# Splitting q flat on 128 partitions and spreading it with transfers, and GpSimd's prefetch work moved between fold and normalisation

**Trace summary.** How to read it: one execution, slowest core, us unless ns; L and a number is a source line. 1 busy time by engine, 2 the same in 40 slices (tenths; PEclk the granted TensorE clock), 3 DMA queues, 4 the chain that set the end, 5 groups by cost and what they waited for, 6 DMA issues and landing times.

```text
span 1009.9 us, 15142 instructions
## 1 busy us (share of the span) xinstructions
PE 993.9 (98%) x5742; PEld 920.7 (91%) x5742; DVE 667.3 (66%) x1061; ACT 466.8 (46%) x964; POOL 270.1 (27%) x264
## 2 busy tenths in 40 slices
PE   8999999989999999999999999999999999999998
PEld 7999999888999999999999999998898899889887
DVE  7888888769877644446544458788776555664453
ACT  7999999944433432114232126544443223332232
POOL 3668688964640000000000042234100100000000
PEclk9999999999999999999999999999999999999999
DMA  6555445538878585545555543766776555475432
GB/s 148 118 120 129 118 120 124 174 101 329 313 270 322 203 320 224 214 188 198 212 224 190 188 177 137 250 235 251 265 281 250 178 188 206 157 250 193 185 122 104
DMA packets 95575, 201.33 MB, mean 199 GB/s; under 512 B 62096, under 2 KB 72336, under 8 KB 82576
## 3 DMA queue, kind: packets, MB, share of 16 engines
q1 hardware_dynamic: 94448, 200.11, 57.1%
q10 hardware_dynamic: 1056, 0.26, 0.1%
HBM read 139.46 MB, written 56.17 MB: 194 GB/s over the span
## 4 chain that ended last, share of the span: by engine, by line
PE 74%; DVE 1%; issue 0%
PE ps_h L1051 40%; PE ps_y L1097 20%; PE ps_y L1078 14%; DVE Wh L1552 0%; DVE X L1756 0%; DVE kept L1520 0%; DVE y_sb L1775 0%; DVE X L1539 0%; DVE val L1539 0%
## 5 line engine op out<-in xcount | busy, mean ns | idle before, releaser
L1051 PE MATMUL ps_h<-xs_hi,Wh 128*128 128x384 f32 x1680 | 431.5, 337 | 4.2 <-DVE Wh L1552 1.3
L1051 PEld LDWEIGHTS ps_h<-xs_hi,Wh 128*128 128x128 f32 x1680 | 302.9, 188 | 28.4 <-DVE Wh L1552 2.9
L1097 PE MATMUL ps_y<-Wo,u_hi 128*128 128x512 f32 x576 | 179.1, 392 | 0.0
L1051 PE MATMUL ps_h<-xs_lo_t,Wh 128*128 128x384 f32 x480 | 161.4, 336 | 0.0
L1078 PE MATMUL ps_y<-u_hi,Wo 128*128 128x512 f32 (+1 forms) x576 | 143.8, 336 | 0.1
L1319 ACT ACTIVATE X<-X 128x768 f32<-128x768 f32 x84 | 70.8, 843 | 151.2 <-DVE X L1535 115.7
L1051 PE MATMUL ps_h<-xs_lo_b,Wh 128*128 128x384 f32 x360 | 120.8, 335 | 0.0
L1291 ACT ACTIVATE kept<-ps_h 128x384 f32<-128x384 f32 x60 | 29.1, 485 | 195.9 <-PE ps_h L1051 195.9
L1097 PEld LDWEIGHTS ps_y<-Wo,u_hi 128*128 128x128 f32 x576 | 105.8, 188 | 12.0
L1097 PE MATMUL ps_y<-Wo,u_lo 128*128 128x512 f32 x288 | 114.2, 397 | 0.0
L1078 PEld LDWEIGHTS ps_y<-u_hi,Wo 128*128 128x128 f32 x576 | 101.1, 188 | 7.2 <-issue 0.4
(11 more groups left out here) (102 smaller groups left out, 1671.0 us busy)
## 6 DMA issues: line engine op xcount, KB each, us to landing
Wh<-wh_kept SPq DMA_DIRECT2D x40, 1792.0 KB, 7.3
wh_kept<-Wh SPq DMA_DIRECT2D x19, 1792.0 KB, 9.2
Wo<-wo_kept SPq DMA_DIRECT2D x28, 1024.0 KB, 6.1
wo_kept<-Wo SPq DMA_DIRECT2D x14, 1024.0 KB, 6.7
raw<-in_moe_w_out SPq DMA_DIRECT2D x14, 512.0 KB, 4.1
o_sum<-o_both SPq DMA_DIRECT2D x32, 144.0 KB, 2.5
rcp_cols<-rcp_rows SPq DMA_DIRECT2D x32, 144.0 KB, 3.4
k_nat<-in_k SPq DMA_DIRECT2D x32, 128.0 KB, 2.6
```

Source lines behind the costliest of these rows:

```text
L1051: last = pe.matmul(bank(m, b), slot[:, part, w, kt, :], moving, start=first and kt == 0 and j == 0, stop=kt == 1 and j == 2, skip_group_ch ...
L1097: last = pe.matmul(ps_y[:, t * BANK:(t + 1) * BANK], u[r % 2][:, f, toks], slot[:, part, f, :], start=first_in_chunk(r) and f == 1 and j == 0,
```

**Starting point.**

| what | before |
|---|---|
| median of 3 runs | 1011.94 us (1009.6 to 1012.62) |
| the profiled execution | 1011.69 us, span 1009.9 us |
| busy share: TensorE, VectorE, ScalarE, GpSimd | 98%, 66%, 46%, 27% |
| granted TensorE clock | 1.00 in every stretch |
| 160 to 200 us: busy TensorE, VectorE, ScalarE, GpSimd | 38.73, 32.77, 37.34, 34.91 us of 40 |
| k_nat<-in_k, 128 KB: issue to landing | 2.6 us |
| o_sum<-o_both, 144 KB: issue to landing | 2.5 us |
| the issue of two q_nat transfers at 87.03 us | 2.38 us |
| GpSimd's wait for the reciprocals before it normalises at 109.74 us | 1.85 us |

**Computes.**

```python
scores = scale * np.matmul(q, k.transpose(0, 1, 3, 2))
scores = np.where(block_i >= block_j, scores, -1000000000.0)   # blocks of 64
attn = np.exp(scores - max); attn = attn / (sum + 1e-09)
x = (attn @ v).transpose(0, 2, 1, 3).reshape(2304, 512)
# first layer: 512 -> 1536 -> 512
g = x @ w_gate
x = (g * (1.0 / (1.0 + np.exp(-g))) * (x @ w_val)) @ w_out
# second layer: 512 -> 2048 -> 512
h = x @ w_in
out = np.where(h > 0.0, h, np.exp(np.minimum(h, 0.0)) - 1.0) @ w_out2
```

**Change tried.** ScalarE writes q's hi part of pairs 1 to 15 in one activation of all 128 partitions and 512 columns into a flat buffer (`q_flat[0]`, the still unused part of `xs_hi` for T4), and VectorE writes the lo part likewise (`q_flat[1]`, the part for B22). SyncE issues four transfers within SBUF per pair, two for each part, that put the halves at their block-diagonal places in `q_hi` and `q_lo`; TensorE's scores wait for them. Pair 0 and the 64 tail positions stay as they were. GpSimd's `first_weights` and `first_x` move from after to before `normalize`; the pieces of x are shifted by one period and their order changes; T4's parts are made by ScalarE and VectorE in period 16; the sums of units 2 and 3 stand both ahead of the last fold; and VectorE's lo parts of matrices 3 to 5 are placed at other points. The diff, with the context cut:

```diff
-        X_FIRST = (B11, B21, T2, T3, T1, B22, T4)
+        X_FIRST = (B11, B21, T3, T2, T1, B22, T4)
...
+        q_flat = [xs_hi[:, x, :, :].rearrange("p k t -> p (k t)")[:, 0:FULL].rearrange("p (b q) -> p b q", q=BLOCK)
+                  for x in (T4, B22)]
         v_nat = sb("v_nat", [P, 2, QT, D], FP32, attn)
...
         qa_hi_done = sem("qa_hi_done")
+        q_spread = [sem(f"q_spread{part}") for part in range(2)]
         s_done = sem("s_done")
...
+            def spread_q(n, part):
+                if n < 1 or n >= PAIRS:
+                    return
+                if part == 0:
+                    at_least(sp, kq_hi_done, kq_hi_at["q", n])
+                    if n > 1:
+                        at_least(sp, s_done, max(s_at[i, n - 2] for i in range(NG_S)))
+                else:
+                    at_least(sp, w_out, w_at["q", n])
+                for h in range(2):
+                    sp.dma_start((q_hi, q_lo)[part][n % 2][half(h), 0:NB - 1, half(h)].bitcast(FP32), q_flat[part][half(h), :, :].bitcast(FP32))\
+                        .then_inc(q_spread[part], 16)
             def store_rcp(n):
...
                 load_v(n + 1)
+                spread_q(n + 1, 0)
+                spread_q(n + 1, 1)
                 store_rcp(n - 1)
...
             def first_x(n):
-                if n == 9:
+                if n == 10:
                     at_least(gp, x_done, 2 * KD)
...
                     x_hi(B21)
-                if n == 10:
+                if n == 11:
                     x_total(T3, 0)
                     x_lo(B11)
-                if n == 11:
+                if n == 12:
                     x_total(T2, 0)
                     x_lo(B21)
-                if n == 12:
+                    x_hi(T3)
+                if n == 13:
                     x_total(T4, 0)
                     x_hi(T2)
-                    x_hi(T3)
-                if n == 13:
+                    x_hi(T1)
+                if n == 14:
                     gp.wait_ge(x_summed, 4)
+                    x_lo(T3)
                     x_lo(T2)
-                    x_lo(T3)
-                if n == 14:
-                    x_hi(T1)
                     x_lo(T1)
+                if n == 15:
+                    gp.wait_ge(q_spread[1], 32 * (PAIRS - 1))
                     x_hi(B22)
-                if n == 15:
                     x_lo(B22)
-                    x_hi(T4)
-                    x_lo(T4)
             def next_x(r):
...
                     if n == PAIRS - 1:
-                        gp.wait_ge(w_summed, 4 * (matrices(1)[0] + 1))
+                        gp.wait_ge(w_summed, 4 * 4)
                 gp.tensor_tensor(o_sum[half(h), :], o_both[half(h), h, :], o_sum[half(h), :], ALU.add)\
...
             def period(n):
                 fold(n - 2, 0)
-                normalize(n - 2)
+                if here(n - 2):
+                    gp.wait_ge(fold_done, 2 * (n - 2) + 2)
                 first_weights(n)
                 first_x(n)
+                normalize(n - 2)
                 split_v(n + 1)
...
                 if n == PAIRS:
-                    sums(unit_at["hidden", matrices(1)[0]])
+                    sums(2)
+                    sums(3)
                 fold(n - 1, 1)
-                if n == PAIRS + 1:
-                    sums(unit_at["hidden", matrices(1)[1]])
...
                 at_least(pe, w_out, max(w_at[what, n] for what in (("k", "t", "q") if i == NG_S - 1 else ("k", "q"))))
+                if n > 0:
+                    at_least(pe, q_spread[0], 32 * n)
+                    at_least(pe, q_spread[1], 32 * n)
                 at_least(pe, p_done, s_before[i, n])
...
                 at_least(act, kq_done, kq_at["q", n])
-                kq_free(n)
+                if n > 0:
+                    at_least(act, q_spread[0], 32 * (n - 1))
+                    at_least(act, w_out, w_at["q", n - 1])
+                    act.activation(q_flat[0][:, :, :], w_cols("q", FULL).rearrange("p (b q) -> p b q", q=BLOCK),
+                                   ACT.Copy, scale=SCALE).then_inc(kq_hi_done, 1)
+                    return
...
                 if n == PAIRS:
+                    x_to_hi(T4, 0)
...
             def x_to_hi(x, k):
-                act.wait_ge(prod_done, 7 * last_of[k - 1] + X_ORDER.index(x) + 1)
-                if k < NCH:
+                if k > 0:
+                    act.wait_ge(prod_done, 7 * last_of[k - 1] + X_ORDER.index(x) + 1)
+                else:
+                    act.wait_ge(x_hi_done, 6)
+                if 0 < k < NCH:
                     at_least(act, x_done, PAIRS)
-                else:
+                elif k >= NCH:
                     at_least(act, y1_out, KD * (k - NCH + 1))
...
             def q_to_lo(n):
...
                     return
+                if n > 0:
+                    at_least(dve, kq_hi_done, kq_hi_at["q", n])
+                    at_least(dve, q_spread[1], 32 * (n - 1))
+                    dve.scalar_tensor_tensor(q_flat[1][:, :, :], w_cols("q", FULL).rearrange("p (b q) -> p b q", q=BLOCK),
+                                             SCALE, q_flat[0][:, :, :].bitcast(FP32), ALU.mult, ALU.subtract)\
+                        .then_inc(w_out, 1)
+                    return
                 for h in range(2):
...
                     take_u3(0)
+                    at_least(dve, x_split, 6)
+                    x_to_lo(T4, 0)
                 maxima(n, 5)
...
                 take_c12(1)
+                lo_part(3, 0)
+                lo_part(3, 1)
             def pair_1():
...
                 activated1(0, 1)
-                lo_part(3, 0)
                 take_u3(2)
...
                 take_c22(2)
-                lo_part(3, 1)
+                lo_part(3, 2)
                 take_c21(2)
-                lo_part(3, 2)
+                u_to_lo(0, 1)
                 take_c12(2)
-                u_to_lo(0, 1)
                 out_lo(0)
...
                 gated(1, 0)
+                take_c22(3)
                 lo_part(4, 1)
-                take_c22(3)
+                take_c21(3)
                 lo_part(4, 2)
-                take_c21(3)
-                lo_part(5, 0)
                 take_c12(3)
-                lo_part(5, 1)
-                lo_part(5, 2)
+                for i in range(3):
+                    lo_part(5, i)
             def pair1(r):
...
```

**Effect.** New time over old: 1.0158, so slower.

The changed kernel takes 1026.24 us (median of 4 runs, 1024.67 to 1028.86) beside 1010.91 us for the kernel before (4 runs). The ratio is 1.0158, with a 95% interval of 1.0142 to 1.0173: slower by about 15 us. The profiled execution took 1028.86 us, with a span of 1027.1 us and a mean granted clock of 0.992; another run of the same kernel took 1024.67 us at 0.998.

A forecast was written before the change was run, and what follows sets the result against it. The prediction took TensorE to bound attention at about 11.9 us per pair. Its terms, -2.5 (flat split) - 0.6 - 1.5 (GpSimd's places, earlier sums) + 3 (queue), were summed to nearly -2 us: 1010 us, range 1003 to 1018.

The forecast's parts named there:

- The pace before: Attention: TensorE sets the pace of about 11.9 us per pair of heads, busy 23.96 of 24 us from 36 to 60 us.
- What the flat split saves: Attention, q's parts: frees 0.6 us of ScalarE and 0.7 us of VectorE per pair, worth 2 to 3 us over fifteen pairs.
- For gaps that its modelled ends hide: Attention, TensorE: 0.2 us per pair allowed as gain, although the profile shows almost no idle time there.
- GpSimd's new places and the earlier sums: 180 to 200 us: half of TensorE's 1.2 us loss returned; 200 to 240 us: earlier weight sums return 1 to 2 us.
- The queue: SyncE in attention: four added transfers per pair at about 0.5 us cost 2 us, filling a free gap of 2.2 us.
- Slow issues: SyncE's queue: a slow issue or crowded ring uses up some half a microsecond of slack before the scores; 3 us charged.
- The way to the other side: Attention: the spread lands late in every pair, 0.6 us each, 9 us in all, making the kernel about 1019 us.

**Why the prediction was wrong.**

The main cause of the measured 15 us is the time that SyncE spends issuing transfers. Before, its issues filled 9.7 us of the 11.9 us of a pair without a slow issue. The change adds four (the spreads, which put q's halves at their places), 2.75 us together, and the queue then needs 12.4 us for each pair, more than TensorE needs (11.9 us), plus what its slow issues take. Pairs came 13.1 us apart. With q written in place again, and everything else as changed, the kernel took 1009.7 us. With four copies per pair added to that, for which TensorE never waits, it took 1025.0 us, so the issues alone do nearly all of it.

- **The pace before.** Right: TensorE set it, at 11.9 us per pair. With q in place it was busy 159.73 of 160 us.
- **What the flat split saves.** The sizes were right (0.6 us of ScalarE, 0.7 us of VectorE per pair), but the 2 to 3 us given for them were not there. With v loaded for two pairs alone, so that the queue had room and the flat split was in use, pairs came 12.10 us apart beside 12.11 in the kernel before, and the kernel took 1012.8 us, 2.3 us more. That run still pays for the spreads, so the saving by itself was not measured. "For gaps that its modelled ends hide" was an allowance without a row behind it.
- **GpSimd's new places and the earlier sums.** Forecast at about 2 us. The kernel with these alone took 1009.7 us, a ratio of 0.9993 (0.9983 to 1.0003): within the noise, and 2 us lie outside the interval.
- **The queue.** This is the step that failed, in size. The prediction saw that "the queue becomes full", but took 0.5 us for an issue from the q loads (0.94 us for two), and so 2 us for four, which just fitted a gap of 2.2 us. The q loads were the cheapest row of this size: two loads of k, as large, took 1.19 us. A spread issue took 0.64 us. 2.75 us do not fit in 2.2 us: the excess of 0.5 us comes back on every pair (12.39 us instead of 11.91), 7 us in 15 pairs.
- **Slow issues.** The prediction named them and charged 3 us in all, as chance losses of a chain with half a microsecond of slack. But once the queue is the bottleneck, a slow issue has no gap to fall into. Pairs took 13.13 us instead of the 12.39 us of one without a slow issue, 0.74 us each, of which 0.57 us were slow issues and 0.16 us waits of SyncE. The kernel before had as many slow issues (0.63 us a pair) but lost 0.20 us (12.11 instead of 11.91). The difference of 0.54 us makes 8 us in 15 pairs. The averages say it in one sum: before, SyncE waited 2.0 of 12.11 us per pair, so its queue was taken for 10.1 us, slow issues included; with 2.75 us more it is 12.8 us, and even with the forecast 2 us it would have been 12.1 us, as much as the whole pair.
- **The total.** 7 and 8 us are an estimate by 15 equal pairs, and their sum meets the 15.3 us between the medians partly by luck. In the profiled executions the first layer starts 17.6 us later: 2.1 us arise ahead of the first o_sum transfer, 13.2 us in the 13 pairs behind it, and 2.4 us after the last of these, where the clock was at half.
- **The way to the other side.** The prediction let it run over a spread that lands late, 0.6 us per pair and 1019 us. Late it was: scores waited up to 2.1 us. But that was the form of the loss and not its cause. Spreads issued ahead of v's loads made the kernel slower still (1031.2 us), and copies for which TensorE doesn't wait cost almost as much as the spread (1025.0 us beside 1026.2). The latency itself stayed at 2.6 us, as expected.

So the mechanism was seen and put in the sum at 3 us, where it took about 16.5 us (1026.2 less 1009.7). The sum as written, -2.5 - 0.6 - 1.5 + 3, is -1.6 us and not nearly -2, which changes nothing here. A queue that is filled to the brim has to be treated as the new bottleneck: its sum of issues, slow ones included, is compared with the pace, and the difference is multiplied by the number of rounds.

**What to carry to other kernels.**

Add up the issues of each queue over one round of the pipeline, as for any engine, and set the sum beside the round's length; a queue has no busy column in the profile, and its free time is the gap in its timeline. Moving work from an engine that isn't the bottleneck to transfers paid nothing here, because the queue had no room for the number of issues. Take its free time as the mean over several rounds, which holds the slow issues too, and not from one clean round. Fewer, larger transfers kept more room: two issues of 256 KB per pair cost 4.7 us in this kernel, four of 128 KB 15.3 us, four of 16 KB 11.3 us. But the large copies also made the stores behind them longer (2.35 us instead of 1.59 us for four small stores). Whether the spread would pay when issued by an engine other than SyncE was not tried. When a wait grows, ask what stands ahead of the late transfer in its queue before blaming the transfer.

**What the hardware showed.**

An issue of SyncE for these copies took 0.6 us nearly regardless of size (596 ns for 16 KB, 637 ns for 128 KB, 622 to 648 ns for 256 KB). Other kinds took from 0.32 us (the 1.1 KB stores of reciprocals) to 0.65 us, and those stores took 2.35 us instead of 1.59 us for four behind two copies of 256 KB. Now and then an issue took 1.2 to 2.1 us, for whatever transfer it met: 1546 ns for a spread, 1.43 us for a load of k, 2.09 us for one o_sum transfer in the kernel with fewer loads of v. What makes these slow is open. The Trainium skill says in "DMA: Bandwidth & Descriptors", section "Issuing engines are not separate DMA queues", that starting transfers from several engines saves only the sequencer's time, "which is usually small relative to the DMA itself". Here it was 0.64 us beside 2.6 us to landing for one spread, so small by itself, but not in the sum of a pair: there the trace shows it as the bottleneck.

TensorE's clock fell after it had stood still ahead of scores that need the spread. The stretches around the longest wait in the profiled execution of the changed kernel (width, busy and count of TensorE, its weight loads, VectorE, ScalarE and GpSimd; granted clock; DMA share and GB/s):

```profile
201.00:203.00 2.00, 0.08 (x1) 0.00 (x0) 1.49 (x3) 1.72 (x5) 2.00 (x3) 1.00 0.72 152
203.00:206.00 3.00, 2.87 (x14) 2.90 (x15) 0.42 (x2) 0.66 (x3) 2.51 (x5) 0.50 0.79 306
206.00:210.00 4.00, 4.00 (x20) 3.96 (x20) 2.40 (x6) 1.69 (x7) 1.41 (x1) 0.52 0.96 246
```

TensorE was busy 0.08 of 2 us, and for the 7 us behind it the granted clock was 0.50 to 0.52, the level of 1.2 GHz: 20 matmuls in 4 us, where the kernel before started about 31 (189 in 24 us, of a somewhat different mix). As an estimate, half the clock over 7 us costs some 3 us, behind one wait of 2.05 us. The same execution shows a clock of 0.50 three times more, from 19 to 22, 60 to 63 and 138.5 to 141 us; the second came after a wait of 1.90 us ahead of 58.02 us, the third after one of 1.34 us ahead of 136.20 us. The kernel before had a mean clock of 1.000. It is a side effect and not the main cause: the run of the same kernel at a mean clock of 0.998 took 1024.67 us, still 14 us more than the kernel before.
